# Two of five Gram evictions on VectorE, diagonal copies two blocks sooner, and a table load behind a row load

**Profile.** The page is one execution under the profiler, slowest core; times in us unless marked ns, Lnnn a source line. Parts: engine busy times, 40 slices in busy tenths (PEclk is TensorE's granted clock), DMA queues, the critical chain, the costliest instruction groups (busy, mean ns, idle before and its releaser), DMA issues.

```text
span 942.9 us, 26324 instructions
## 1 busy us (share of the span) xinstructions
PE 854.0 (91%) x11113; PEld 813.8 (86%) x11113; DVE 597.1 (63%) x1183; ACT 423.8 (45%) x816; POOL 179.4 (19%) x195
## 2 busy tenths in 40 slices
PE   0769988989989988989789899999999999999998
PEld 1669878888878887979788799999999999999998
DVE  8895867867866876461366746757367574775522
ACT  1565338338337338334165245632455334652311
POOL 5260362272372281240000000000000000000000
PEclk9878999997997998989899999999999999999999
DMA  9751473673573672265780010000100020000000
GB/s 314 216 184 47 152 254 126 191 252 119 183 255 108 194 256 85 62 164 168 265 345 1 1 51 22 1 1 24 49 22 1 1 72 1 22 2 1 22 22 22
DMA packets 58677, 100.79 MB, mean 107 GB/s; under 512 B 28529, under 2 KB 40562, under 8 KB 54898
## 3 DMA queue, kind: packets, MB, share of 16 engines
q1 hardware_dynamic: 58562, 99.11, 31.7%
HBM read 76.40 MB, written 22.70 MB: 105 GB/s over the span
## 4 chain that ended last, share of the span: by engine, by line
PE 40%; DVE 9%; ACT 1%; issue 1%; DVEq 0%; ACTq 0%
PE psum L1376 18%; PE psum L1436 9%; PE psum L1402 8%; PE psum L1456 2%; DVE stats L1245 1%; PE psum L1472 1%; DVE res L1255 1%; DVE hid L1191 1%; DVE cv L1268 1%; DVE res L1236 1%; DVE cv L1266 1%; DVE tok L1247 1%; DVE xn L1180 1%; DVE gs L1186 1%; DVE res L1237 1%
## 5 line engine op out<-in xcount | busy, mean ns | idle before, releaser
L1376 PE MATMUL psum<-xn,w 128*128 128x384 f32 x640 | 125.1, 339 | 0.2 <-DVE xn L1180 0.2
L1376 PEld LDWEIGHTS psum<-xn,w 128*128 128x128 f32 x640 | 110.5, 188 | 1.1 <-issue 0.6
L1376 PE MATMUL psum<-xs,w 128*128 128x384 f32 x512 | 96.7, 341 | 7.6 <-PEq L1587 5.4
L1376 PEld LDWEIGHTS psum<-xs,w 128*128 128x128 f32 x512 | 91.0, 193 | 8.0 <-issue 8.0
L1402 PE MATMUL psum<-w,gs 128*128 128x320 f32 x576 | 90.0, 310 | 5.4 <-DVE gs L1186 5.3
L1402 PEld LDWEIGHTS psum<-w,gs 128*128 128x128 f32 x576 | 86.2, 188 | 7.2 <-DVE gs L1186 7.2
L718 PE MATMUL bank<-at,kb 64*64 64x64 f32 x1536 | 51.9, 236 | 37.7 <-DVE kb L502 21.2
L718 PEld LDWEIGHTS bank<-at,kb 64*64 64x64 f32 x1536 | 46.8, 147 | 41.6 <-issue 34.5
L441 POOL TENSOR_TENSOR xi<-xi,w_end 40x320 f32<-40x320 f32 x44 | 31.0, 723 | 201.3 <-issue 146.2
L533 DVE TENSOR_TENSOR inv<-inv,outer 128x31 f32<-128x31 f32 (+15 forms) x186 | 64.9, 349 | 6.4
L531 DVE TENSOR_TENSOR outer<-low,inv 128x31 f32<-128x31 f32 (+15 forms) x186 | 62.4, 335 | 5.0
(11 more groups left out here) (128 smaller groups left out, 1668.5 us busy)
## 6 DMA issues: line engine op xcount, KB each, us to landing
kb<-in_kb SPq DMA_DIRECT2D x24, 512.0 KB, 7.6
rt<-in_rt SPq DMA_DIRECT2D x12, 1024.0 KB, 7.9
w_in<-in_tables SPq DMA_DIRECT2D x13, 499.0 KB, 3.9
high_scratch<-w_in SPq DMA_DIRECT2D x13, 499.0 KB, 4.0
low_scratch<-w_in SPq DMA_DIRECT2D x13, 499.0 KB, 3.8
at<-in_a SPq DMA_DIRECT2D x6, 1024.0 KB, 5.0
zt<-in_vt SPq DMA_DIRECT2D x12, 512.0 KB, 9.1
w_in<-in_w SPq DMA_DIRECT2D x18, 260.0 KB, 4.6
```

Source lines behind the costliest of these rows:

```text
L1376: last = mm(ps[bank][:, 0:HALF], a[:, 128 * f:128 * f + 128], y[:, HALF * half:HALF * (half + 1)], start=(i == 0), stop=(i == len(every) - 1))
```

**Old kernel.**

- runs: 949.1, 949.88, 952.96 us, median 949.88
- profiled execution: 944.68 us, its span 942.9 us
- TensorE busy: 854.0 us (91%)
- VectorE busy: 597.1 us (63%)
- ScalarE busy: 423.8 us (45%)
- GpSimd busy: 179.4 us (19%)
- TensorE's granted clock, mean: 0.958
- attention block: to about 466 us

**Task.**

```
for t in range(S):
    y[:, :, t] = einsum('bhd,bhde->bhe', rt, state)
    Sa = einsum('bhde,bhe->bhd', state, at)
    state = state * wt[:, :, None, :] - einsum('bhd,bhe->bhde', Sa, bt)
    state = state + einsum('bhd,bhe->bhde', vt, kt)
```

**Change tried.** Three edits. First, for steps 2 to 5 (`SHARED = 2`, the Grams made in STEP) VectorE makes the two lower corner evictions of `gram` c=1, and ScalarE waits for them (`s_lower`) before its last eviction of that bank. Second, in STEP the job `diag` moves from behind the third c=0 Gram to behind `y:0:1:3`, ahead of the third c=1 Gram, and `halve:2` moves from ahead of `y:0:1:2` to behind `diag`. Third, the two loads of `w2` move from `tables` to `late`, behind the load of the rows.

```diff
-gram:2:1:0:0 sub:1 fetch:2 sub:1 sub:1 gram:2:1:1:0 unsplit:1:0:0 halve:2 y:0:1:2 eye:2:0:0 gram:2:0:0:0 y:0:1:3:0
-gram:2:1:0 gram:2:1:1 gram:2:0:0 y:0:1:3 gram:2:1:2:0 gram:2:1:3:0 gram:2:1:3 gram:2:1:2 gram:2:0:1:0 gram:2:0:1
-mj:1:0:0:0 mj:1:0:1:0 mj:1:0:1 mj:1:0:0 gram:2:0:3:0 gram:2:0:2:0 gram:2:0:2 diag:1:0:0 gram:2:0:3 mt:1:0:0:0 mt:1:0:0
+gram:2:1:0:0 sub:1 fetch:2 sub:1 sub:1 gram:2:1:1:0 unsplit:1:0:0 y:0:1:2 eye:2:0:0 gram:2:0:0:0 y:0:1:3:0 gram:2:1:0
+gram:2:1:1 gram:2:0:0 y:0:1:3 diag:1:0:0 halve:2 gram:2:1:2:0 gram:2:1:3:0 gram:2:1:3 gram:2:1:2 gram:2:0:1:0
+gram:2:0:1 mj:1:0:0:0 mj:1:0:1:0 mj:1:0:1 mj:1:0:0 gram:2:0:3:0 gram:2:0:2:0 gram:2:0:2 gram:2:0:3 mt:1:0:0:0 mt:1:0:0
...
+SHARED = 2
...
+    s_lower = sem("s_lower")
...
+            if stage == "late":
+                load_rows(1)
+
                 for k, part in enumerate(("high", "low")):
                     sp.dma_start(w2[:, k, :, :].rearrange("p f d -> p (f d)").bitcast(F32), dram[part][:, W1:W1 + W2]).then_inc(s_w2, 16)
-            if stage == "late":
-                load_rows(1)
...
+            elif stage == "gram" and g >= SHARED:
+
+                fill_of(dve, job)
+                grams = ps[place[job][0]][:, :].rearrange("p (h t) -> p h t", h=NH)
+                slots_b = slice(b // 2 * 2 * NH + b % 2, (b // 2 + 1) * 2 * NH, 2)
+                for cc in range(2):
+                    lower = slice(C * cc + Q, C * cc + C)
+                    last = nc.vector.tensor_scalar(gram_b[lower, slots_b, :], grams[lower, :, Q:C], -1.0, None, ALU.mult)
+                last.then_inc(s_lower, 1)
...
                     nc.scalar.mul(gram_b[upper, slots_b, :], grams[upper, :, 0:Q], -1.0)
-                    lower = slice(C * cc + Q, C * cc + C)
-                    nc.scalar.mul(gram_b[lower, slots_b, :], grams[lower, :, Q:C], -1.0)
+                    if g < SHARED:
+                        lower = slice(C * cc + Q, C * cc + C)
+                        nc.scalar.mul(gram_b[lower, slots_b, :], grams[lower, :, Q:C], -1.0)
                 if g > 1:
 
                     fill_of(act, ("mj", g - 2, 0, 1))
+                if g >= SHARED:
+
+                    act.wait_ge(s_lower, NB * (g - SHARED) + b + 1)
                 nc.scalar.mul(gram_m[:, g % 2, slots_b, :], grams[:, :, Q:C], -1.0).then_inc(drained[bank], 1)
```

**After the run.** Faster: a run takes 1.1% less time than it did.

The changed kernel took 940.84 us, the median of 4 runs (932.45 to 942.49), against 949.49 for the kernel before in the same session (947.86 to 952.96): a ratio of 0.9894, 95% interval 0.986 to 0.9929. The forecast was 941.7, the range 935 to 947. The ten runs of both together have a median of 936.8.

The account below looks back on a forecast made before the run. TensorE's own work bounds the attention part, except idle time at hand-overs (ScalarE's queue holds `pu`) and before the channel part (late rows). 5.4 - 0.3 + 3.1 = 8.2 us off 949.88 gives 941.7, range 935 to 947.

Parts of the forecast that it names:

- The hand-over term: Four hand-overs with Gram evictions between time steps: `pu` starts sooner, 5.4 us gained in sum, bounds 4.2 and 6.1.
- The first part of the term: In those four hand-overs `pu` starts 1.36 us behind the `mt` product's end: 4.2 us gained.
- The second part: TensorE waits less for the first Gram block's bank, drained 0.74 us earlier: between nothing and 1.9 us, taken as 1.2.
- VectorE's eviction: One new 32x256 eviction from PSUM on VectorE takes 0.41 us, bounds 0.3 to 0.7.
- rival E: VectorE's new evictions take far longer than 0.41 us and ScalarE waits from 0.75: slower, 959.1 at 1.5 each; 5%.
- The last hand-over: No Gram block there; `diag` now goes ahead of `mj`, so `pu` comes later: 0.3 us lost.
- The `w2` term: End of the attention part: y rows no longer queue behind `w2`, rows ready sooner, 3.1 us gained, 0 at worst.
- rival D: `w2` move gives nothing: y rows stay behind `w1`, or `w2` traffic slows rows and channel block's start; 944.8 us, 10%.
- The clock at the boundary: At the first up-projection TensorE's low clock stays although the gap shrinks to 2.3 us; no gain counted, 2.7 us possible.
- rival B: Shorter gaps spare TensorE low-clock stretches, 2.7 us at the first up-projection, 1.8 in a hand-over: 937 us, 22%.
- C: Hand-over gain absorbed: `pu` starts sooner, but VectorE's inverse chain or loads set the next `unsplit`; 947.1 us, 13%.
- steps 1 to 2 us shorter: Expected sign in the profile after: `pu` to `pu` 1 to 2 us less than 70.6, 71.1 and 72.3.

Follow-up runs that it names:

- e1: The changed kernel with the `w2` loads left in their old place, so only the hand-over edits: 935.06 us against 948.18 before, 0.9885.
- e5: The changed kernel itself, unaltered, measured a second time in another session: 934.04 us against 950.23 before, 0.9869.
- e6: The changed kernel with the two `w2` loads moved on behind SyncE's last y stores: 940.16 us, 0.9913.
- e8: The changed kernel with 14 unread 128x128x128 products behind TensorE's last y product, to keep it busy over the block boundary: 937.67 us, 0.9883.
- e9: The changed kernel with the two `w2` loads in the channel block, behind the small load `odd_in`: 935.46 us against 948.43 before, 0.9879.
- e2: The kernel before with only the move of the `w2` loads behind the rows: 945.43 us against 948.18, 0.9961.
- e3: The kernel before with only VectorE's evictions added, job order and `w2` as before: 948.04 us, 0.9987.
- e7: VectorE's evictions plus, on GpSimd only, `halve:2` moved behind `diag`; ScalarE's order and `w2` as before: 941.61 us against 950.23 before, 0.9918.
- e11: The changed kernel with four unread 128x128x128 products ahead of each step's first `pu`: 942.66 us, 0.9941.
- e10: The changed kernel with a second, unread 32x224 eviction ahead of each of VectorE's 32, and a wait between: 936.99 us, 0.9896.
- e4: The kernel before with only the new order of `diag` and `halve:2`, all evictions on ScalarE, `w2` as before: 950.99 us, 1.0043.

**Why the prediction was right.**

**How good the hit is.** The first measurement, 940.84, lies 0.9 us from the forecast. That closeness is luck: four runs that spread over 10 us made it, the second measurement is 7.7 us below the forecast and outside the range, and the ten runs together lie 4.9 below. The terms are what to judge.

**The hand-over term: right, 5.4 forecast, about 5.1 measured.** Six profiles show both edits (the change, e1, e5, e6, e8, e9): the sums of their four hand-overs are 52.2, 50.9, 53.5, 50.1, 52.6 and 51.3, mean 51.8, against 56.9 before. e2 has the hand-overs of before too, and 57.9. The first part of the term, 4.2 for `pu` 1.36 behind the `mt` product's end, measured 4.4: the four lags were 1.30, 1.32, 1.29 and 1.31 where they had been 2.41, 1.84, 2.08 and 3.27. The second part, 1.2 for a sooner `mt` product, measured 0.7 on the mean of the six (51.8 - 5.2 = 46.6 against 47.3), and between 2.4 and minus 1.0 in single executions; e2, with 49.4 for that part, shows that one profile of before is no firm base either, so the second part is not told from noise. The 0.05 in the 1.36, for waking ScalarE, for which the prediction named no row, is 216.53 to 216.58 in the rows above. The forecast of `pu` 12 to 13.5 us behind `eye`'s start came out as 12.2 to 13.6 in the change, with 14.5 once in e5, where the `mt` product itself ended late. The cause is shown: ScalarE's queue held `pu`, and GpSimd's `diag` stood right behind it, so that e3 keeps 8.2 of the 9.6 us of lag and e7, with one piece moved on GpSimd, 5.25. In the second and third hand-overs of e3 GpSimd was done 14.2 and 14.5 us after T, about when `pu` had started before (14.24 and 14.21). In the old order ScalarE's queue lets `pu` start 14.21 to 14.24 us after T, in six of the eight hand-overs of before and e2; in the other two, 14.87 and 14.61, GpSimd's `diag` was later still.

**VectorE's eviction: 0.41 us taken, 0.42 measured** (median of 32, 0.416 to 0.431), and 0.44 from start to start. The cover against rival E was there. The Trainium skill ("VectorE: DVE Perf Modes", the section on the TRN2 errata) gives VectorE 120 cycles and one for each element from PSUM. By its clock of 0.96 GHz that is an estimate of 0.39 us for 256 elements; the trace shows 0.03 more.

**The last hand-over: 0.3 lost forecast, 0.4 measured** (6.32 to 6.74 us).

**The `w2` term: the mechanism right, the size off, 3.1 forecast, 1.3 to 1.8 measured.** The rows' low half ended at 462.64, to the hundredth what the prediction said, but by luck: the prediction kept the old place of the last y eviction (461.28) and so left out the hand-overs' gain, and 4.3 us more of low time behind the last `pu` made up for it. What holds is the mechanism: the rows' load was issued at 452.53 (453.4 forecast), and the low half of the rows follows right behind VectorE's last y eviction. The step that failed is the next one, that the first up-projection follows VectorE's rows. All engines pass one boundary there, and SyncE's came last: its six y stores, behind the `w2` loads, took 4.22 us instead of 2.83, to 463.88, and TensorE started 0.70 later. All thirteen profiles agree: the start is the later of the rows' end + 0.5 (465.78 to 466.26 before, 463.08 to 463.55 in e9) and SyncE's last issue + 0.7 (463.88 to 464.58 in the change, 457.44 to 458.13 in e8, 456.05 to 456.72 in e6). TensorE's idle time went from 5.43 to 3.68 us, 1.75 less; the cut from `pu` to the first up-projection, compared with e1 and e5 and taking half the difference in low time off, gives 42.19 - 39.98 - 0.95 = 1.3. `w2` itself was in time. But the second half of rival D ("the `w2` traffic slows the rows and the start of the channel block") came true in part: not the rows but SyncE's issues were slowed, and TensorE began 1.5 us later for it in the change and 0.9 in e5 than 0.48 behind the rows.

**The clock at the boundary: it moved, where the prediction let it stand.** On the mean of 30 us behind the first up-projection it is 0.89, against 0.91 before. But the first 32 up-projections took 7.36 us instead of 8.28, at 0.72 over their first 6 us instead of 0.55, and it is the sixteen at 474.17 that ran slower, 4.56 instead of 3.02. The gap did not shrink to the 2.3 us of the forecast but to 3.68. Where it was 2.21 us (e9 and e11), the first 32 took 5.81 and 5.82 us, with a granted clock of 1.00 over the first 6 us in e9: 2.5 us less than before, near the 2.7 of rival B. The Trainium skill ("TensorE: Matmul & The Clock Gate", Part 1) says that activity releases the throttled state, by which a shorter gap may keep the upper level; the traces of e8 and e9 agree. The gain didn't last to the end: in both the lower level came back in later groups, so that e8 kept 0.4 us against e5 and e9 none.

**The rivals.** C fell: a stretch between hand-overs was 55.0 us where the clock was high (e5, twice), and the two of before that are 56.33 and 56.90 come to 55.2 with half their low time taken off. But "steps 1 to 2 us shorter" was no good test in one profile: from `pu` to `pu` it was 70.18, 67.76 and 71.73, that is 0.4, 3.4 and 0.6 less, by where the low stretches fell. D fell in its first half (e2), and came in part in its second. E fell with the 0.42 us, and e10 shows that its waits do begin between 0.44 and 0.87.

B is true in part, and it is what carries e5 out of the range. Over 31 runs of before the span falls by 6.4 us for each 0.01 of mean clock. The table gives the mean span and mean clock of each kernel's runs, and the span taken to a clock of 0.958 by this slope. Single runs lie some 2 us off such a line, so the last column is good to 1 or 2 us. If a shorter wait itself raises the clock, that part of its gain is left out of it.

```
                        runs   span    clock   at 0.958
before (e1's session)    31   947.3   0.9553    945.6
before (e5's session)    16   947.7   0.9541    945.2
before (e9's session)    23   947.0   0.9554    945.3
change, first             4   937.4   0.9555    935.8
change, e5                6   934.7   0.9620    937.2
e1 hand-overs only        8   935.2   0.9617    937.6
e2 w2 only               12   943.6   0.9558    942.1
e3 evictions only        12   946.3   0.9544    944.0
e4 diag only             12   949.8   0.9494    944.3
e6 w2 after the stores    6   938.5   0.9585    938.8
e7 GpSimd's order        11   939.9   0.9596    940.9
e8 boundary filled        6   936.0   0.9593    936.9
e9 w2 in next block       6   933.8   0.9598    935.0
e10 evictions twice      12   936.6   0.9612    938.6
e11 added products       12   941.2   0.9609    943.1
```

At equal clock the change is worth 8 to 10 us, around the 8.2 of the sum, and what lies beyond that in e5's 16 is clock. The pair is more than its parts here too: 8.0 for e1, 1.6 and 1.3 for e3 and e4. So e4's loss of 2.8 us in the medians goes with its lower clock. In these three sessions, on three chips, the clock went with the kernel: before, e2, e3 and e4 have 0.949 to 0.956, and all those with VectorE's evictions and GpSimd's `diag` ahead of the halving have 0.9585 to 0.962 (e1, e5 to e11), worth 3 to 5 us by the slope. The first measurement of the change, 0.9555, doesn't show it, with four runs. The prediction gave B's mechanism no term, only a chance. Which shorter wait it is that raises the clock is open; adding products at the two places tried (e8, e11) didn't raise it further.

**What to carry to other kernels.**

When two engines deliver to one consumer within a few tenths of a microsecond, price the edits as a pair: alone, one gave 0.1 us here and the other cost 2.8 (1.6 and 1.3 gained at equal clock), and both together took 13.1 off (8.0). At a boundary that all engines pass, ask which one arrives last after the edit, the DMA-issuing queue included, and what the moved transfers do to its issue times and to a small load behind them. When a group runs faster by the clock, look at the next dozen groups as well before counting it, and check whether a wait behind it was there before. Read a gain of 1% by cutting the trace at fixed events and noting the time at the lower clock in each cut, since one profile showed 2.4 us of it and another 10.8.

**What the runs showed that was not expected.**

- The granted clock differs from run to run of one kernel, 0.949 to 0.969 on the mean, and carries the time with it, 942.5 to 932.1 us. In the attention part the low stretches fall at other hand-overs each time (22.1 us of low time between hand-overs in one profile of the change, 6.7 in another).
- SyncE's DMA issues were slower right behind the `w2` loads: six stores took 2.49 us with these behind them (e6, e9), 2.83 before and 2.67 to 3.43 in the kernels that load `w2` ahead of the rows, and 3.68 to 4.52 with them between the rows and the stores (4.22, 3.68 and 4.52 in the change, e5 and e8).
- A load of 1.5 KB issued at 456.53 behind `w2`'s two loads of 1280 KB was there only at 464.05 (e6), 7.5 us later; ahead of it (e9) it was issued at 463.37 and used at 464.71, 1.3 us later.
- TensorE lost 1.09 us inside a Gram block with no wait to name (`issue`, at 212.64), and 4.9 us in four such stops between 100 and 500 us (before: 6.9 in seven). What they are was not tried.
